# Reordered instruction streams in a fused attention, MLP and expert kernel

### Which function is being tuned?

```python
# attention: 4 batches, 8 heads, 768 positions, head size 64
scores = scale * np.matmul(q, k.transpose(0, 1, 3, 2))
keep = is_sink | in_window            # 4 sinks, a window of 128
a = softmax of the kept scores
attn = np.matmul(a, v)
x = attn as 3072 tokens x 512
# MLP
a = x @ w1; b = x @ w2                # 512 -> 1024
x = ((a * b) @ w3) @ w_out            # 1024 -> 1024 -> 512
# experts
logits = x @ w_gate + modality_bias[modality_id]
e_idx = np.argmax(logits, axis=1)
out[mask] = gate_w[mask, None] * (np.maximum(x[mask] @ w1[e], 0.0) @ w2[e])
```

### What does the change do?

Seven places in the orders of TensorE, ScalarE and VectorE differ. No instruction is added or dropped. One wait is loosened: before a group's first a product TensorE waits for all evacuations of the group before but the last two, as these are from other banks than acc_a; before the first group it no longer waits for them at all.

```diff
--- before.py
+++ after.py
@@ -961,7 +961,8 @@
                         pe.wait_ge(wide_lo, NWO + KD)
                 if k == 0:
                     pe.wait_ge(xT_lo_done, GT * g + GT)
-                    pe.wait_ge(x2_taken, 2 * GT * g)
+                    if g > 0:
+                        pe.wait_ge(x2_taken, 2 * GT * g - (2, 0)[which])
                 cols = slice(k * P, (k + 1) * P)
                 for c in chunks:
                     mm = triple_w(pe, o[:, 0:GN], hi[:, c, cols], lo[:, c, cols], xT_w[:, 0, c, :], xT_w[:, 1, c, :],
@@ -1144,11 +1145,11 @@
             gate_sum(3)
             fold_product(5, 1)
             gate_T(4)
+            fold_product(5, 2)
             attn_transposes(t[2])
             attn_values(t[1])
             pe.wait_ge(w3T_lo, 12)
             attn_scores(t[2])
-            fold_product(5, 2)
             pe.wait_ge(scores_read, 5)
             fold_T(6)
             fold_product(5, 3)
@@ -1157,9 +1158,9 @@
             gate_parts(4)
             fold_product(6, 1)
             gate_sum(4)
-            attn_probsT(t[2])
             fold_product(6, 2)
             fold_T(7)
+            attn_probsT(t[2])
             gate_T(5)
             fold_product(6, 3)
             attn_transposes(t[3])
@@ -1447,8 +1448,8 @@
             gate_T(2)
 
             exps(t[1], 0)
+            gate_parts(2)
             exps(t[1], 1)
-            gate_parts(2)
             gate_whole(3)
             fold_parts(3)
             take_w3T(5)
@@ -1465,8 +1466,8 @@
             take_w3T(6)
 
             exps(t[2], 0)
+            gate_parts(4)
             exps(t[2], 1)
-            gate_parts(4)
             gate_whole(5)
             fold_parts(5)
             mlp_x(t[1])
@@ -1482,8 +1483,8 @@
             w2_part(0)
             w2_part(1)
             gate_T(6)
+            mlp_x(t[2])
             w2_part(2)
-            mlp_x(t[2])
             gate_whole(7)
             w2_part(KD - 1)
             fold_parts(7)
@@ -2025,8 +2026,6 @@
                     gate_weights(FOLD - 1)
                 mlp_u(g, 2)
                 mlp_uT(g, 2)
-                if tb.i == 1:
-                    take_v_sinks(tb.b)
                 mlp_u(g, 3)
                 mlp_uT(g, 3)
                 mask_scores(tb, 0)
@@ -2035,12 +2034,14 @@
                 mlp_u(g, 4)
                 sums(tb, 1)
                 mlp_uT(g, 4)
+                if tb.i == 1:
+                    take_v_sinks(tb.b)
                 mlp_u(g, 5)
                 mlp_uT(g, 5)
+                take_probsT(tb, 0)
+                take_probsT(tb, 1)
                 if g == GROUPS - 2:
                     first_expert()
-                take_probsT(tb, 0)
-                take_probsT(tb, 1)
                 mlp_u(g, 6)
                 mlp_uT(g, 6)
                 mask_scores(tc, 0)
@@ -2246,10 +2247,11 @@
                     if k < KD:
                         unit_w2(u, buf, k)
                 buf = buf_of(u + 1)
-                for c in range(KD):
+                for c in range(KD - 1):
                     unit_w1(u + 1, buf, c)
                 unit_x(u + 1, 0)
                 unit_y(u, 0)
+                unit_w1(u + 1, buf, KD - 1)
                 next_gates(u, 1)
 
             with ve.Fori(1, PAIRED) as u:
```

### What did one profiled run look like?

The page is one execution under the profiler, slowest core; times in us unless marked ns, Lnnn a source line. Parts: engine busy times, 40 slices in busy tenths (PEclk is TensorE's granted clock), DMA queues, the critical chain, the costliest instruction groups (busy, mean ns, idle before and its releaser), DMA issues.

```text
span 953.3 us, 19865 instructions
## 1 busy us (share of the span) xinstructions
PE 919.1 (96%) x6994; PEld 851.9 (89%) x6994; DVE 568.0 (60%) x1381; ACT 402.0 (42%) x961; POOL 177.1 (19%) x287
## 2 busy tenths in 40 slices
PE   7998999999999999999999999997999999999995
PEld 6777899989999999999899999996899999999994
DVE  6876574564565564565564562368566666666655
ACT  3555443342342343343333332252544445555553
POOL 2441112222221241231231221001100000110000
PEclk9999999999999999999999999999999999999998
DMA  7644033222222222222222212045611116111111
GB/s 233 178 138 138 17 78 83 66 68 67 60 74 76 67 68 67 67 69 74 67 79 56 68 45 78 16 180 138 232 44 44 44 44 220 45 45 44 46 50 38
DMA packets 106892, 78.99 MB, mean 83 GB/s; under 512 B 85311, under 2 KB 85311, under 8 KB 106816
## 3 DMA queue, kind: packets, MB, share of 16 engines
q1 hardware_dynamic: 102288, 64.32, 23.5%
q0 software_dynamic: 4240, 13.66, 3.9%
q10 hardware_dynamic: 288, 0.00, 0.0%
HBM read 56.70 MB, written 21.53 MB: 82 GB/s over the span
## 4 chain that ended last, share of the span: by engine, by line
PE 81%; DVE 7%; issue 5%; POOL 3%; ACT 2%; DMA 1%; ACTq 0%; SPq 0%; POOLq 0%; DVEq 0%
PE acc_a L321 5%; PE acc_b L321 5%; PE acc_b L323 5%; PE acc_b L322 5%; PE acc_a L323 5%; PE acc_a L322 5%; PE attn L919 4%; PE misc L317 4%; PE misc L315 4%; PE misc L316 4%; PE attn L317 2%; PE attn L316 2%; PE attn L315 2%; PE acc_a L315 2%; PE acc_b L315 2%
## 5 line engine op out<-in xcount | busy, mean ns | idle before, releaser
L1291 ACT ACTIVATE ew<-raw_e 128x1024 fp32r (+1 forms) x108 | 109.4, 1050 | 18.1 <-issue 18.1
L759 POOL TENSOR_TENSOR probs<-scores,row_inv 128x256 f32<-128x256 f32 x96 | 67.3, 723 | 255.7 <-DVE row_inv L1775 255.7
L321 PE MATMUL acc_b<-xT_w,w 128*128 128x384 f32 x256 | 89.4, 349 | 2.8 <-DVE ab L1819 2.8
L321 PE MATMUL acc_a<-xT_w,w 128*128 128x384 f32 x256 | 90.3, 353 | 1.3 <-DVE xT_w L1812 0.7
L323 PE MATMUL acc_b<-xT_w,w 128*128 128x384 f32 x256 | 86.5, 338 | 0.0
L323 PE MATMUL acc_a<-xT_w,w 128*128 128x384 f32 x256 | 86.5, 338 | 0.0
L322 PE MATMUL acc_b<-xT_w,w 128*128 128x384 f32 x256 | 86.4, 338 | 0.0
L322 PE MATMUL acc_a<-xT_w,w 128*128 128x384 f32 x256 | 86.4, 337 | 0.0
L1909 DVE TENSOR_TENSOR ew<-raw_e,ew 128x1024 fp32r<-128x1024 f32 x56 | 64.9, 1220 | 30.1 <-ACT ew L1291 30.1
L1312 ACT ACTIVATE scores<-scores,neg_max 128x136 f32<-128x136 f32 x192 | 75.7, 398 | 13.7 <-DVE neg_max L1765 13.7
L1819 DVE TENSOR_TENSOR ab<-acc_b,ab 128x384 f32<-128x384 f32 x64 | 35.5, 554 | 72.2 <-PE acc_b L323 72.0
(11 more groups left out here) (352 smaller groups left out, 2785.2 us busy)
## 6 DMA issues: line engine op xcount, KB each, us to landing
raw_e<-in_moe_w SPq DMA_DIRECT2D x24, 512.0 KB, 7.6
raw<-in_moe_w SPq DMA_DIRECT2D x16, 512.0 KB, 5.9
x_in<-routed SPq DMA_DIRECT2D x29, 257.0 KB, 2.9
q_nat<-in_q SPq DMA_DIRECT2D x24, 256.0 KB, 3.2
k_nat<-in_k SPq DMA_DIRECT2D x24, 256.0 KB, 3.9
v_nat<-in_v SPq DMA_DIRECT2D x24, 256.0 KB, 4.2
x_mid<-x_out SPq DMA_DIRECT2D x24, 256.0 KB, 2.0
x_in<-x_mid SPq DMA_DIRECT2D x24, 256.0 KB, 2.7
```

Source lines behind the costliest of these rows:

```text
L321: pe.matmul(o, w_hi, x_hi, start=start, stop=False, skip_group_check=True)
L759: pool.tensor_tensor(probs[:, at, side * HALF:(side + 1) * HALF], scores[:, at, side, SINKS:], row_inv[:, at].unsqueeze(2).broadcast_to([P ...
L1291: return act.activation(o, i, ACT.Copy)
```

### How long did it take before?

| | |
|---|---|
| time before, median of 3 (range) | 956.71 us (955.9 to 958.34) |
| the profiled execution's own time / its span | 954.95 us / 953.3 us |
| TensorE busy | 919.1 us (96%) |
| VectorE busy | 568.0 us (60%) |
| ScalarE busy | 402.0 us (42%) |
| GpSimd busy | 177.1 us (19%) |
| granted TensorE clock, mean | 0.996 |
| TensorE starts fold_product(5, 2) behind the scores of the third tile | 66.39 us |
| its wait for an evacuation into row_third, once | 0.6 us |
| VectorE's copies from the own scores of that tile end | 67.58 us |

### What was expected?

TensorE is busy for 919.1 of 953.3 us, so only its short waits can be won: 3.4 + 1.8 + 0.7 + 0.5 + 0.6 + 1.1 = 8.1 us, less 1.1 us for new waits, gives 949.7 us, range 947.4 to 952.6.

### What happened to the run time?

Change in run time: -0.93%.

| | before | changed kernel |
|---|---|---|
| median time | 956.73 us (955.9 to 958.34, 4 runs) | 947.84 us (947.51 to 948.79, 4 runs) |
| profiled execution: time / span | 954.95 / 953.3 us | 947.91 / 946.3 us |
| mean granted TensorE clock there | 0.996 | 0.994 |

The ratio of the times is 0.9907, with a 95% interval of 0.989 to 0.9924: 8.9 us faster. The two profiled executions differ by less, 7.0 us, and why is part of the finding.

A forecast was written before the change was run, and what follows sets the result against it.

The forecast's parts named there:

- reserve of 1.1 us: Whole kernel: 1.1 us taken off the 8.1 us sum, as some gain should come back as new small waits.
- split of the sink values behind block 4, three groups: Main loop, three head batches: 2.8 us of acc_b waits and 0.6 us of waits for probabilities go, 3.4 us.
- start stage without the x part: Start stage: earlier lg copy 1.9 us, third tile's probabilities' transposes 0.6 us, less the quarter product's loss; together 1.8 us.
- x of the third tile ahead of the third part of w2: Start stage: taking the third tile's x ahead of the w2 parts saves 0.7 us.
- first expert's choice behind the probabilities: Choosing the first expert behind the probabilities saves 0.5 us.
- looser wait ahead of the last group's first product: Last group: the looser wait saves 0.6 us.
- last result ahead of the last split: End, single one-tile unit: leaving the last of four splits behind its result brings that forward by about 1.1 us.
- The moved quarter product: Start stage: removes 0.5 us of the 0.9 us wait at right, but opens about 1.2 us for reading the scores.

### Why was the prediction right, and where its steps missed?

The forecast was 949.7 us with a range of 947.4 to 952.6; 947.84 us was measured. The direction and the main causes held. The sum of the steps came out 8.4 us in place of 8.1 us, but by errors that cancel: 1.0 us too little for the start stage, 0.7 us too much for one step that gave nothing. That the two sums are so close is luck. A reserve of 1.1 us had been taken off the sum, and the measured gain, 8.9 us in place of 7.0 us, left the time 0.4 us from the fast end of the range.

**The main cause of the gain is that TensorE, busy for 96% of the span, no longer stands for VectorE's late product and for ScalarE's late copy.** In three groups VectorE had waited for sink values that GpSimd was still masking, and all its work behind them was late: counted from the first tile, its next product came 1.7 us later than in a kernel with only the split of these values moved. In the start stage ScalarE now copies the parts of the gate sums (lg) ahead of an exponential. The kernel before with nothing changed but the place of the sink split took 953.7 us in place of 956.85 us, and with the start stage's part alone 953.57 us. In the traces of the kernel before and after, counted from the first tile, these are 3.2 us (1.08, 1.05 and 1.07 in the three groups) and 2.8 us, of which 1.0 and 1.33 us lie at the two gate sums. The copies of lg were not run by themselves, nor were the two steps of 0.7 and 0.9 us in the table; their sizes are read from the two traces.

By step, forecast and measured:

| step | forecast | measured |
|---|---|---|
| split of the sink values behind block 4, three groups | 3.4 | 3.2 |
| start stage without the x part | 1.8 | 2.8 |
| x of the third tile ahead of the third part of w2 | 0.7 | 0.0 |
| first expert's choice behind the probabilities | 0.5 | 0.7 |
| looser wait ahead of the last group's first product | 0.6 | 0.9 |
| last result ahead of the last split | 1.1 | 0.8 |
| sum | 8.1 | 8.4 |

- **The sink split fitted into VectorE's idle time, nearly.** The forecast compared its two instructions (1.1 us) with 1.17 us of idle time, read in a group that has no such split. In the new place they took 1.8 us, from 191.89 to 193.74 us, as they run beside GpSimd's normalisation, and VectorE's product of block 5 started right behind them; TensorE did not wait for acc_b. GpSimd's sink probabilities came late, though: the wait of 0.2 us for the probabilities did not go, as was forecast, but became one of 0.4 us for the sink probabilities in each of the three groups (1.2 us in all). With the split moved and nothing else, the first group shows how 1.06 us comes of this. The pause at acc_b had cost 1.2 us where 0.94 us is listed: the matmuls on its two sides start 1.28 us apart in place of 0.17 us, and the next one another 0.1 us late. The stretch of the probabilities' transposes behind it takes 1.63 us in place of 1.49 us.
- **The removed waits gave more than their listed length.** At the second gate sum, 1.17 us listed, TensorE's next landmark came 1.33 us sooner; at the first sum, 0.74 us listed, 1.0 us; the 0.62 us wait of the last group gave 0.86 us by the next group's x transposes. The first matmul behind a pause is longer (the matmul on xT_w behind the last group's wait 0.42 us, its neighbours 0.34 us), and short pauses beside the wait go with it. The two gate sums so make 0.4 us of the 1.0 us by which the start stage was forecast too small.
- **The moved quarter product was rightly seen as a cost, but mis-sized.** One of the four quarter products of a block of the folded matrix was moved ahead of the third tile's scores. A new wait of 1.2 us for the reading of the scores, less a removed one of 0.5 us, was forecast, a loss of 0.7 us. Both waits are in the traces (1.16 and 0.47 us). With the product put back alone the stage got 0.29 us shorter, not 0.7 us. The other 0.4 us must lie in small pauses that no line lists as a wait; they were not traced one by one. It is another 0.4 us of the 1.0 us in the start stage; the last 0.2 us stay unexplained.
- **The step that failed is x of the third tile, "saves 0.7 us".** VectorE and ScalarE take this tile's attention output (x) ahead of the third part of w2, as TensorE had waited for it. That wait of 0.72 us did go, and the wait for the last gate weights grew from 0.29 to 1.05 us. VectorE had to finish the same run of splits ahead of those weights in either order: its last one there started 3.13 us earlier (at 94.77 and 91.64 us), no more than the 3.25 us that the stage had gained by the fourth tile's q transposes ahead of it. With x put back in the changed kernel the first group stood at 2.83 us gained in place of 2.84 us. The wait had been counted where it stood, without asking which engine's work ended behind it.
- **The reserve of 1.1 us for new small waits was not needed.** New waits came (1.2 us for the scores, 0.8 us more for the gate weights, three of 0.4 us for the sink probabilities), but they are inside the measured steps above, and the medians show no further loss. What the profiled execution of the changed kernel does lose is of the clock, and it is no cost of the change. TensorE ran dry for 4.45 us ahead of the loop of expert units, where by the kernel's text it waits for tables from VectorE. Its granted clock fell to 0.50, the 1.2 GHz level, within this stretch, stayed there for the first 4.65 us of the loop, and came back to 2.4 GHz. The profiled execution of the kernel before stood for x_in in two pieces (1.75 and 0.65 us) and then only 3.11 us, and kept the full clock. This makes the 1.7 us that the changed kernel's trace loses in the loop against the other, and nearly all of the difference between 7.0 us in the profiled executions and 8.9 us in the medians. In the profiles of the kernels with the sink part or the start part alone, which have the same code there as the kernel before, the idle time was 4.5 us, and the clock fell too (mean 0.63 and 0.50 in the loop's first 4.6 us):

```profile
665.90:670.50 4.60, 4.59 (x26) 4.59 (x27) 0.55 (x2) 1.33 (x2) 2.04 (x2) 0.63 0.61 186
```

```profile
665.40:670.00 4.60, 4.59 (x21) 4.59 (x22) 0.55 (x2) 1.33 (x2) 2.04 (x2) 0.50 0.59 183
```

The first row is of the kernel with the sink part, the second of that with the start part; the column ahead of the last two is the granted clock.

Twenty transposes that fill the idle time kept the clock at 1.00 and made the changed kernel 946.26 us, 1.6 us less. So the profiled execution of the kernel before was an uncommonly good one. Its time was 954.95 us at a mean clock of 0.996; the 24 executions of that kernel beside the experiments had 0.990 to 0.995 and took 955.65 to 958.39 us. The Trainium skill, "TensorE: Matmul & The Clock Gate", section "Why this matters for your kernels", says that idle gaps between bursts of matmuls bring the array back to the half rate; the trace agrees, with idle times of 4.45 to 5.0 us behind which it fell, and 3.11, 2.5 and 2.4 us behind which it did not.

What stays open: the account of the waits gives 8.4 us, the medians 8.9 us. At a mean clock of 0.995 the six runs of the kernel before lie at 955.65 to 956.07 us and the changed one at 947.77 us, about 8.1 us apart; the lower clocks of most runs of before (18 of 24 at 0.993 or less, against 1 of 4 of the changed kernel) would make up the rest. The kernel with the start part alone points the same way: its median is 3.3 us below, its trace 2.8 us, and its four executions at 0.995 took 952.84 to 953.56 us, about 2.8 us below those six. But the mean also counts the time behind TensorE's last work, where a lower clock costs nothing (0.50 from 940 us on in the changed kernel with the transposes, whose mean was 0.997), so equal means are only roughly equal losses. A fall in the start stage, behind the pauses that the change removes, was seen in one trace of the old order and cost 1.6 us. That the change makes such falls rarer is likely from this, but four runs don't show it.

### What carries over to other kernels?

Where one engine is busy nearly all the time, list its waits and ask of each what its releaser was held by; moving an instruction that waits for a third engine behind a block where its data is there gave back 3.2 us here. The wait need not stand right behind the late instruction: here it came one block later. Before a wait is counted as saved, look at the releaser's own run of work: if that run must end ahead of the next wait in either order, the time only moves there, as the 0.7 us of x did. And look for idle stretches of TensorE of some microseconds even where the wait itself can't be shortened: cheap transposes in them can keep the clock, worth 1.6 us here.

### What did the runs show that was not expected?

- One idle stretch of 4.45 us cost, besides itself, 1.7 us at half clock: 22 matmuls in 4.65 us, where the kernel before had 38 in its profiled execution. The listed waits ahead of the loop come to 5.5 us in both, but in the changed kernel the rows of x_in had come earlier (waits of 0.31 and 0.74 us in place of 1.75 and 0.65 us), so the last piece was longer.
- The clock can fall behind several short pauses. Behind the stretch from 72 to 76 us, in which TensorE was busy for 2.24 of 4 us, it fell to 0.50 in one execution of the kernel before with added transposes much further on; in the profiled execution of the kernel before, with the same order and waits there, it stayed at 1.00.
- Beside each other, VectorE's sink split and GpSimd's normalisation were both slower: the split's instructions took 0.84 and 0.98 us in place of 0.42 and 0.68 us, GpSimd's two groups 1.74 and 1.09 us in place of 1.56 and 0.65 us, with the split moved and nothing else. The Trainium skill, "SBUF — State Buffer", section "Who interferes with whom", says that the two engines share a pair of ports that one instruction holds at a time, for copies in the two-port modes and for VectorE instructions with two inputs in SBUF; the rows agree. No run here told the port from another cause.
- Bringing the last result forward by 1.14 us brought the end forward by 0.8 us only: from the result to the end it took 9.6 us in the changed kernel and 9.3 us with the old order.
